# Attention, MoE and token mixer on one core: Q, K, V buffers moved, half of the first MoE mix inside attention's last two pairs, weights cast one pair earlier

**Profiler page.** One profiled execution on the slowest core, in us unless ns is written; L12 is line 12 of the kernel. 1 busy time (PEld: TensorE's weight loads), 2 busy tenths in 40 slices (PEclk: granted clock), 3 DMA queues, 4 the chain that ended last, 5 costly groups with the idle time before them and its releaser, 6 DMA issues.

```text
span 843.8 us, 14155 instructions
## 1 busy us (share of the span) xinstructions
PE 810.8 (96%) x4848; PEld 738.9 (88%) x4848; DVE 350.7 (42%) x688; ACT 264.6 (31%) x661; POOL 266.8 (32%) x199
## 2 busy tenths in 40 slices
PE   6999999996899999999999999999999999999998
PEld 5777777774889898989898988999999999999998
DVE  6546655555545454545557172230222312132220
ACT  5766666673332323232311422220201102010110
POOL 5467756552534434344445880000000000000000
PEclk9999999998899999999999999999999999999999
DMA  6544454421200000000003400000000000000001
GB/s 216 171 128 131 158 167 133 143 88 43 85 0 1 0 0 0 0 0 0 0 0 149 150 1 0 0 1 1 38 0 37 0 37 0 0 37 0 37 0 37
DMA packets 25811, 41.99 MB, mean 50 GB/s; under 512 B 3649, under 2 KB 14657, under 8 KB 25793
## 3 DMA queue, kind: packets, MB, share of 16 engines
q1 hardware_dynamic: 25792, 41.77, 14.9%
HBM read 36.97 MB, written 4.79 MB: 49 GB/s over the span
## 4 chain that ended last, share of the span: by engine, by line
PE 89%; DVE 6%; issue 2%; ACT 1%; DMA 0%; DVEq 0%; POOL 0%; ACTq 0%; SPq 0%; POOLq 0%
PE PS L344 70%; PE PS L362 7%; PE PS L379 4%; PE PS L415 3%; PE PS L401 3%; DVE NMAX L579 1%; DVE XSL L749 1%; PE PS L514 1%; DVE XSH L747 1%; DMA QR<-in_qT 0%; DVE RA L714 0%; ACT PR L833 0%; DVE XU L622 0%; DVE TURNED L598 0%; PE PS L389 0%
## 5 line engine op out<-in xcount | busy, mean ns | idle before, releaser
L946 ACT ACTIVATE HH<-PS 128x384 fp32r<-128x384 f32 x72 | 35.4, 492 | 239.1 <-PE PS L344 239.1
L579 DVE TENSOR_REDUCE NMAX<-PS 128x1 f32<-128x64 f32 (+2 forms) x144 | 68.2, 482 | 80.4 <-PE PS L362 79.3
L344 PE MATMUL PS<-UH,C_HI 128*128 128x384 f32 x288 | 96.2, 334 | 0.0
L344 PE MATMUL PS<-UL,C_HI 128*128 128x384 f32 x288 | 96.2, 334 | 0.0
L344 PE MATMUL PS<-UH,C_LO 128*128 128x384 f32 x288 | 96.2, 334 | 0.0
L344 PE MATMUL PS<-HH,C_LO 128*128 128x384 f32 x288 | 96.2, 334 | 0.0
L344 PE MATMUL PS<-HH,C_HI 128*128 128x384 f32 x288 | 96.2, 334 | 0.0
L344 PE MATMUL PS<-HL,C_HI 128*128 128x384 f32 x288 | 96.2, 334 | 0.0
L799 DVE SCALAR_TENSOR_TENSOR HL<-PS,HH 128x384 fp32r<-128x384 f32 x72 | 40.1, 558 | 120.1 <-ACT HH L946 120.1
L833 ACT ACTIVATE PR<-PS,NMAX 128x64 f32<-128x64 f32 (+2 forms) x144 | 76.3, 535 | 14.3 <-DVE NMAX L579 14.2
L856 ACT COPY PT<-PS 128x512 f32<-128x512 f32 (+3 forms) x128 | 61.3, 493 | 48.7 <-PE PS L379 48.7
(11 more groups left out here) (106 smaller groups left out, 1764.5 us busy)
## 6 DMA issues: line engine op xcount, KB each, us to landing
QR<-in_qT SPq DMA_DIRECT2D x16, 576.0 KB, 5.0
C_RAW<-in_w_c SPq DMA_DIRECT2D x2, 3072.0 KB, 10.6
KR<-in_kT SPq DMA_DIRECT2D x16, 288.0 KB, 3.9
SPREAD<-inverse SPq DMA_DIRECT2D x32, 144.0 KB, 3.0
VB<-in_v SPq DMA_DIRECT2D x16, 256.0 KB, 2.7
out<-XU SPq DMA_DIRECT2D x5, 768.0 KB, 3.2
WKR_RAW<-in_w_kr SPq DMA_DIRECT2D x8, 384.0 KB, 3.5
WV_RAW<-in_w_v SPq DMA_DIRECT2D x8, 256.0 KB, 4.0
```

The costliest lines, as they stand in the source:

```text
L344: last = nc.tensor.matmul(o, a, b, start=start and i == 0, stop=stop and i == n - 1)
L579: nc.vector.tensor_reduce(NMAX[:, j:j + 1], scores_of(s, j), AX_X if width(j) <= 512 else mybir.AxisListType.XY, ALU.max, negate=True).the ...
L946: nc.scalar.activation(HH[:, f, :], PS[:, f % 3, 0:TILE], ACT.Relu).then_inc(h_hi, 1)
```

**Old kernel.**

- median of three runs: 845.78 us (844.96 to 846.36)
- the profiled execution: 845.61 us, span 843.8 us
- PE busy: 810.8 us (96%)
- DVE busy: 350.7 us (42%)
- ACT busy: 264.6 us (31%)
- POOL busy: 266.8 us (32%)
- chain of waits, by engine: PE 89%, DVE 6%, issue 2%, ACT 1%

**Computes.**

```python
# attention: q, k, v are (4, 8, 576, 64); mask by blocks of 64
scores = scale * np.matmul(q, k.transpose(0, 1, 3, 2))
attn = exp(where(mask, scores, -1e9) - rowmax); attn = attn / (sum + 1e-09)
x = np.matmul(attn, v)              # -> (4, 576, 512)

# MoE: d_model 512, d_ff 1024
x_prev = x shifted by one token
xk = mu_k * x + (1.0 - mu_k) * x_prev
xr = mu_r * x + (1.0 - mu_r) * x_prev
k = np.maximum(xk @ w_k, 0.0)
v = k * k @ w_v
r = 1.0 / (1.0 + np.exp(-(xr @ w_r)))
x = r * v

# token and channel mixer
u = x + (np.maximum(x.T @ w_tok1, 0.0) @ w_tok2).T
out = u + np.maximum(u @ w_ch1, 0.0) @ w_ch2
```

**Change tried.** The buffers of Q, K and V get other places, so that XH and XL of the first mix and RA and RB lie beside what the last pairs still use: RA and RB no longer share room with QR, and the first four XH and XL lie over KR and QR. VectorE makes products 0 and 1 of tile 0 in pair 14's step and 2 and 3 in pair 15's, and 4 to 7 after the last results of attention are kept. ScalarE's casts are placed to match, with 4 to 7 after its last step. The weights of an iteration are cast at the end of its first step (s = 0) rather than its second. The loops of ScalarE are unrolled at the end for this, and GpSimd's wait for all scores before the mix is gone.

```diff
@@ -122,16 +122,16 @@
 
 
         PT = at("PT", TOK + 12800, [28 * P])
-        SPREAD = [at("SPREAD0", TOK + 27136, [S]), at("SPREAD1", P3 + 5120, [S])]
-        VB = at("VB", P3, [2, NCH, P])
-
-
-        QH = at("QH", R, [2, NB, 2, BLOCK], F32R)
-        QL = at("QL", R + 9216, [2, NB, 2, BLOCK], F32R)
-        KH = at("KH", R + 18432, [2, S], F32R)
-        KL = at("KL", P3 + 7424, [2, S], F32R)
-        KR = at("KR", P3 + 12032, [2, S])
-        QR = at("QR", P3 + 16640, [2, NB, 2, BLOCK])
+        SPREAD = [at("SPREAD0", TOK + 27136, [S]), at("SPREAD1", R + 21504, [S])]
+        VB = at("VB", P3 + 30720, [2, NCH, P])
+
+
+        KR = at("KR", R, [2, S])
+        KH = at("KH", R + 6144, [2, S], F32R)
+        QR = at("QR", R + 12288, [2, NB, 2, BLOCK])
+        QH = at("QH", P3, [2, NB, 2, BLOCK], F32R)
+        QL = at("QL", P3 + 9216, [2, NB, 2, BLOCK], F32R)
+        KL = at("KL", P3 + 18432, [2, S], F32R)
 
         o = R + 143360
         IDF = at("IDF", o, [P])
@@ -640,6 +640,27 @@
                     ws = bass.ds(it * n, n)
                     nc.vector.tensor_copy(hi[:, ws], raw[:, ws]).then_inc(wb_hi, 1)
 
+            def mix(t, js=range(8)):
+
+                for j in js:
+                    c, z = j % CD, j // CD
+                    n = t * 8 + j
+                    if j < 2:
+
+                        if later(t):
+                            dve.wait_ge(k_sq, t * NF1)
+                            dve.wait_ge(k_lo, t * NF1)
+                    else:
+                        dve.wait_ge(mixed, n - 1)
+                        dve.wait_ge(x_lo, n - 1)
+                    xc = xu(t, c * XC, XC).rearrange("p (h n) -> p h n", h=2)
+                    ra = RA[:, j % 2, :].rearrange("p (h n) -> p h n", h=2)
+                    rb = RB[:, j % 2, :].rearrange("p (h n) -> p h n", h=2)
+                    nc.vector.tensor_scalar(ra, xc[:, :, 1:GUARD], MU[:, z, c:c + 1], None, ALU.mult).then_inc(mu_x, 1)
+                    dve.wait_ge(mu_x, n + 1)
+                    nc.vector.scalar_tensor_tensor(out=rb, in0=xc[:, :, 0:HT], scalar=OMU[:, z, c:c + 1], in1=ra,
+                                                   op0=ALU.mult, op1=ALU.add).then_inc(mixed, 1)
+
             def step(it, s, before, more, casts):
                 nxt, then = ahead(it, s, 1), ahead(it, s, 2)
                 for j in range(NB):
@@ -655,7 +676,11 @@
                         keep_inverses(it, s)
                     if j == 6 and before:
                         keep_back(*before)
-                if s:
+                    if not more and j in (3, 6):
+                        mix(0, [j // 3 + 1])
+                    if more and not casts and j in (5, 7):
+                        mix(0, [j // 2 - 2])
+                if s == 0:
                     weights_hi(it)
 
             ox = XU[:, :].rearrange("p (t c h n) -> p t c h n", t=TILES, c=CD, h=2)
@@ -682,40 +707,17 @@
             dve.sem_inc(x_front_done, XF_FREE)
             dve.sem_inc(x_back_done, XB_FREE)
             step(0, 0, None, True, True)
+            dve.wait_ge(mu_in, 32)
+            nc.vector.tensor_scalar(OMU[:, :, :], MU[:, :, :], -1.0, 1.0, ALU.mult, ALU.add).then_inc(omu_ready, 1)
             with dve.Fori(0, PAIRS // 2 - 2) as it:
                 step(it, 1, (it, 0), True, True)
                 step(it + 1, 0, (it, 1), True, True)
             step(PAIRS // 2 - 2, 1, (PAIRS // 2 - 2, 0), True, True)
+            dve.wait_ge(omu_ready, 1)
+            dve.wait_ge(x_front_done, 24 + XF_FREE)
+            dve.wait_ge(x_back_done, 8 + XB_FREE)
             step(PAIRS // 2 - 1, 0, (PAIRS // 2 - 2, 1), True, False)
             step(PAIRS // 2 - 1, 1, (PAIRS // 2 - 1, 0), False, False)
-            dve.wait_ge(mu_in, 32)
-            dve.wait_ge(x_front_done, 24 + XF_FREE)
-            dve.wait_ge(x_back_done, 8 + XB_FREE)
-            nc.vector.tensor_scalar(OMU[:, :, :], MU[:, :, :], -1.0, 1.0, ALU.mult, ALU.add).then_inc(omu_ready, 1)
-            dve.wait_ge(omu_ready, 1)
-
-
-            def mix(t):
-
-                for j in range(8):
-                    c, z = j % CD, j // CD
-                    n = t * 8 + j
-                    if j < 2:
-
-                        if later(t):
-                            dve.wait_ge(k_sq, t * NF1)
-                            dve.wait_ge(k_lo, t * NF1)
-                    else:
-                        dve.wait_ge(mixed, n - 1)
-                        dve.wait_ge(x_lo, n - 1)
-                    xc = xu(t, c * XC, XC).rearrange("p (h n) -> p h n", h=2)
-                    ra = RA[:, j % 2, :].rearrange("p (h n) -> p h n", h=2)
-                    rb = RB[:, j % 2, :].rearrange("p (h n) -> p h n", h=2)
-                    nc.vector.tensor_scalar(ra, xc[:, :, 1:GUARD], MU[:, z, c:c + 1], None, ALU.mult).then_inc(mu_x, 1)
-                    dve.wait_ge(mu_x, n + 1)
-                    nc.vector.scalar_tensor_tensor(out=rb, in0=xc[:, :, 0:HT], scalar=OMU[:, z, c:c + 1], in1=ra,
-                                                   op0=ALU.mult, op1=ALU.add).then_inc(mixed, 1)
-
             def squares(t):
                 for f in range(NF1):
                     n = t * NF1 + f
@@ -751,9 +753,9 @@
             dve.sem_inc(k_relu, K_FREE)
             dve.sem_inc(gated, G_FREE)
             dve.sem_inc(a_lo, A_FREE)
-            mix(0)
             keep_front(PAIRS // 2 - 1, 1)
             keep_back(PAIRS // 2 - 1, 1)
+            mix(0, range(4, 8))
             dve.wait_ge(x_front_done, 3 * PAIRS + XF_FREE)
             dve.wait_ge(x_back_done, PAIRS + XB_FREE)
             with dve.Fori(0, TILES - 1) as t:
@@ -860,6 +862,8 @@
                 for j in js:
                     n = t * 8 + j
                     act.wait_ge(mixed, n + 1)
+                    if j == 0 and not later(t):
+                        act.wait_ge(key_lo, PAIRS - 1)
                     if j == 0 and later(t):
                         act.wait_ge(k_ready, t * NF1)
                     if j == CD and later(t):
@@ -877,8 +881,10 @@
                     if more:
                         for j in FOLLOWING[g + 1] if g == 6 else () if g == 7 else FOLLOWING[g]:
                             exponentials(*ahead(it, s, 1), j)
-                    else:
-                        mixed_hi(0, [g])
+                            if isinstance(it, int) and it == PAIRS // 2 - 1 and j in (5, 7):
+                                mixed_hi(0, [j // 2 - 2])
+                    elif g in (3, 5):
+                        mixed_hi(0, [(g + 1) // 2])
             act.sem_inc(exp_done, E_FREE)
             act.sem_inc(pt_ready, PT_FREE)
             act.wait_ge(nmax_zero, 1)
@@ -889,10 +895,13 @@
                 exponentials(0, 0, j)
             keep_turned(0, 0, 0)
             step(0, 0, True)
-            with act.Fori(0, PAIRS // 2 - 1) as it:
+            with act.Fori(0, PAIRS // 2 - 2) as it:
                 step(it, 1, True)
                 step(it + 1, 0, True)
+            step(PAIRS // 2 - 2, 1, True)
+            step(PAIRS // 2 - 1, 0, True)
             step(PAIRS // 2 - 1, 1, False)
+            mixed_hi(0, range(4, 8))
 
 
             def squares_hi(t):
@@ -987,12 +996,12 @@
                 weights_lo(it)
             weights_lo(PAIRS // 2 - 1)
             pool.wait_ge(wb_lo, 2 * (PAIRS // 2))
-            pool.wait_ge(s_ready, 9 * PAIRS)
-
 
             def mix(t):
                 for j in range(8):
                     pool.wait_ge(x_hi, t * 8 + j + 1)
+                    if j == 6 and not later(t):
+                        pool.wait_ge(x_back_done, PAIRS + XB_FREE)
                     low(XL[:, j // CD, j % CD, :], RB[:, j % 2, :], XH[:, j // CD, j % CD, :], x_lo)
 
             def squares(t):
```

**Effect.** Slower: a run takes 1.5% more time than it did.

The changed kernel takes 858.09 us (median of four runs, 857.04 to 859.01) where the kernel before takes 845.37 us: a ratio of 1.0151, with a 95% interval of 1.0132 to 1.0171. It is 12.7 us slower. The forecast was 845.2 us.

A forecast was written before the change was run, and what follows sets the result against it. The prediction took TensorE, held up by other engines at the attention-to-MoE handover, as the bound: -1.2 to -2 plus 1.5 to 2 us, about -0.6 counting a chance of unbroken clock, gave 845.2 us, range 842.0 to 847.2.

The forecast's parts named there:

- the attention loop keeps its sum: Attention loop: its total time stays the same, as casts only change place.
- The handover from attention to the MoE: Stretch from 197 to 224 us, where TensorE is held up by other engines; whole effect about -0.6 us.
- Products 0 and 1 of the first tile's mix: Mix products on VectorE, fitted into its idle 2.24 us before row maxima; they should cost nothing.
- The copy of the inverses behind product 2: VectorE at the handover: product 2 stands before the copy of the last inverses, which comes at about 205 instead of 200.
- Turn groups 4 and 5 of the last pair: TensorE at the handover: these groups start near 207.6 us, as before (207.76).
- The MoE's first matmul: TensorE at the end of the handover: this matmul comes 1.2 to 2 us earlier.
- The wait before the last weighing: TensorE's wait of 2.39 us for a PT copy at the handover; it mostly goes.
- A stall of 1.5 to 2 us before the third k group: TensorE in the MoE: two k groups ahead, it stalls while products 4 to 7 and the relu take about 6.5 us.
- The sentence on the slower side: Handover: inverses copied later still and the new stall adding in full give 847.5 us; chance of slower 0.22.

**Why the prediction was wrong.**

The prediction held that the attention loop keeps its sum because the casts only change place, and left the loop out. That step failed, and it accounts for the miss. The main cause of the 12.7 us is that the weights' casts on VectorE now run at the moment at which GpSimd scales the next keys: two casts take 2.30 us instead of 0.97, once in each of the first seven iterations. They stand ahead of row maxima, and TensorE comes to wait for what follows from those: 0.65 and 0.88 us in such a pair, where it had waited 0 and 0.41. The growth of these waits is 1.1 us a pair; what the rest of the growth is made of wasn't followed. One pair in two grew from 12.11 to 13.67 us. Six of these and a first one that grew by 3.55 us make 12.9 us, of the 12.77 us that the loop lost in the trace.

Three runs show it. With the casts put back into the second pair, but for the last iteration's, and all else as changed, the kernel took 845.26 us. With the casts moved alone, in the kernel before, it took 852.34 us, and its loop was 10.1 us longer than before. And with the casts left where the change puts them, and only GpSimd's second keys held back behind them, it took 846.31 us.

Why the overlap was there to be made and not there before could be read from the profile before. GpSimd's program order had the low parts of the weights next, so it waited for the casts, up to 7.3 us an iteration, and was idle beside them without fail. The casts in an earlier pair meet that wait already fulfilled: GpSimd goes on to the keys, which begin when the last scores of the step are made, at the very moment at which VectorE ends its row maxima and starts to cast. An idle wait that looked like slack was what kept the two engines apart. The price of an overlap stood in that profile as well. The same VectorE operation, the first half of a product of the mix, took 1.67 us beside GpSimd's low part of 1.80 us and 0.41 us while GpSimd was idle (kernel before, timeline 190 to 232 us):

```profile
203.49 1.67 DVE L714 TENSOR_SCALAR RA<-XU,MU 128x384 f32<-128x384 f32 x1 [0.35 <-DVE OMU L694]
...
206.62 0.41 DVE L714 TENSOR_SCALAR RA<-XU,MU 128x384 f32<-128x384 f32 x1
```

What the two do to each other is a wait, not a shared rate. One minus mu, 8 elements a partition, took 1.36 us beside GpSimd's 1.46 us operation and 0.17 us alone. The casts made as reductions took 0.94 and 0.68 us whether GpSimd worked or not. The Trainium skill has this on its page "SBUF — State Buffer", section "Who interferes with whom": a copy, cast or tensor_scalar in a mode that uses both ports holds or awaits a port pair that VectorE and GpSimd have in common, for a whole instruction, and a reduction never does on this chip. The trace agrees, with the 1.36 and 0.94 us just named.

The handover from attention to the MoE was read nearly right in its steps. Its gain was forecast at 0.6 us and came to 1.34 us in the trace. But the move of the casts alone gives more than that: with nothing else moved, the same stretch was 2.9 us shorter than before. With the casts at this place the moved mix thus took about 1.5 us back (single traces, all three).
- Products 0 and 1 of the first tile's mix in VectorE's idle time cost nothing: right, the row maxima behind them still waited for TensorE (1.26 us before the last one).
- The copy of the inverses behind product 2 comes 4 to 5 us later: right. It came at 216.97 us, which is 204.4 when the 12.54 us by which the loop ran late are taken off; the forecast was 205. TensorE waited 4.42 us. With the copy put before product 2 alone, the changed kernel took 852.73 us, 5.4 us less (4.6 us less from pair 14's front weighing to the end): this order cost more than the whole gain of the handover.
- Turn groups 4 and 5 of the last pair start near 207.6 us: right, 207.7 by the same shift.
- The MoE's first matmul 1.2 to 2 us earlier: too little. It came 3.5 us earlier by that shift (227.42 less 12.54, against 218.39), mostly because TensorE was back at its full clock sooner: the front weighing took 1.76 us and the last one 1.64 us, where they had taken 2.83 and 2.60 us. The wait before the last weighing, of which the forecast said that it mostly goes, only fell from 2.39 to 1.24 us.
- A stall of 1.5 to 2 us before the third k group, for the first relu: right in kind, 2.34 us in size.

The first iteration's growth of 3.55 us holds a second term that the forecast put at nothing: the change also moves the operation that makes one minus mu into the loop, beside GpSimd. The overlap of the casts is 1.6 us of the growth, as in the later iterations, and one minus mu is 1.4 us. The rest, about 0.6 us, isn't shown by itself; it goes with TensorE's granted clock, which fell to 0.76 and 0.67 between 30 and 36 us after a wait of 1.93 us. With one minus mu moved into an idle time of VectorE alone, that clock stayed at 1.00, the first pair was 1.8 us shorter, and the kernel took 855.81 us instead of 858.09.

The sentence on the slower side named 847.5 us by a copy of the inverses that comes later still and a stall that adds in full. The stall did, 2.34 us. The copy didn't: it came at 204.4 us, by the shift above, where 205 was forecast. The slowdown came from elsewhere.

The moved mix itself brought nothing as it was written. With the casts in VectorE's idle time before the last maximum, the changed kernel took 842.09 us and the kernel before, with no other edit than this place, 842.18 us. Only with the inverses before product 2, one minus mu in idle time and products 4 and 5 before the last results of attention did it reach 836.4 us, and 835.0 us with the casts in the second pair's idle time. How much of that last step is products 4 and 5 alone wasn't run.

**What to carry to other kernels.**

When an operation of VectorE moves, look up what GpSimd does at the new place and at the old one: a copy, cast or tensor_scalar between SBUF tensors that ran beside an idle GpSimd may double or worse beside a busy one (0.97 to 2.30 us for the two casts, 0.41 to 1.67 us for the first half of a product). A wait that vanishes from one engine's rows starts that engine's next work earlier, and the new neighbour of that work is where the bill comes. A shift of the two casts by one row maximum within the step made 842.1 us of 858.1, so put such work into a stretch in which both engines are idle, and put what another engine waits for ahead of work that itself waits.

**What the runs showed of the hardware.**

- A VectorE operation that waits for GpSimd shows as a long operation and not as idle time. The table of waits between 24 and 180 us names only TensorE before VectorE's operations, beside 0.3 us of issue; one has to compare durations (0.42 to 1.37 us for one cast, 0.16 to 1.36 us for 128x8).
- The wait goes both ways, here unevenly: GpSimd's KR went from 1.15 to 1.34 us, VectorE's cast beside it from 0.42 to 1.37 us.
- The one-element reduction is the slower form alone (0.94 against 0.55 us for 128x768) and the faster one beside GpSimd for both casts together (1.62 against 2.30 us).
- Where the wait of 4.42 us for the inverses went, pair 14's weighing took 1.64 us instead of 3.04 as well. The granted clock, which had averaged 0.78 from the last pair's third turn group to the MoE's first matmul, was 1.00 there. Of the 5.8 us of the two, 4.6 were left at the end.
